# Attention in 64-query blocks with a split step order, first MLP started inside it, second MLP in 512-token blocks

### What does this kernel compute?

```python
scores = (q @ k.T) / sqrt(64) - slope[h] * dist      # dist = n_local for a global key outside the window
scores = where(is_global | (0 <= rel < n_local), scores, -1e9)
a = exp(scores - max); a = a / (sum(a) + 1e-9)
x = (a @ v), heads side by side                      # 1536 x 512
h = x @ w_in                                         # first MLP
solu = h * exp(h - max(h)) / (sum + 1e-9)
x = ((solu - mean) / sqrt(var + 1e-6) * g_ln) @ w_out
h = x @ w1                                           # second MLP
out = (max(h, 0) + alpha * min(h, 0)) @ w2
```

### What was edited?

In the attention a step now handles two tiles of 128 queries of a pair of heads, each cut into two blocks of 64 queries with a window of 168 keys (96 or 32 before, 8 global, the rest its own tile). A score product is 64 deep, 64 wide and has 168 columns, one for each block and head, in one quarter of the array each; the zero-padded queries are gone. The probabilities are transposed in even and odd keys (84 rows each), evacuated by ScalarE and VectorE, and a value product has 64 columns. In a step the transposes of step m - 2 come first, then the value products of step m - 3. The `up` products of the first 128 tokens stand in the last two steps, those of the next ones in the tail. GpSimd multiplies `w_out` by `g_ln` and splits it after the last normalisation, and splits x as well (VectorE did); the layer norm no longer multiplies by `g_ln`. The second MLP works on 512 tokens in blocks of 128 hidden units: `hidden(n)` has 512 columns a matmul, and `project(n - 3)` follows it. The loops are unrolled.

```diff
-    LOCAL_MAX = PREV + 1
...
+    GLOB = 8
+    HALF = P // 2
+    BEFORE = (96, 32)
+    REG = GLOB + P
+    WIN = BEFORE[0] + GLOB + HALF
+    LOCAL_MAX = BEFORE[0] + 1
+    STEPS = UNITS // 2
+    PER_PAIR = TILES // 2
+    ROWS = WIN // 2
+    RING = 4
+    PR = 6
...
+    CT = 512
+    CGROUPS = TOK // CT
+    CPER = CT // GT
+    CTILES = CT // P
+    BLOCKS = CGROUPS * K2
+    LAG_D = 3
+    GRING = 4
+    QUARTERS = 4
+    QF = F2 // QUARTERS
+    SPL = 512
...
+            def load_v(u):
+                par = u % 2
+                wait(sp, pv_done, PER_PAIR * (u - 1))
                 for j in range(2):
-                    sp.dma_start(vcur[:, par, :, j, :], v_h[2 * u + j, :, :, :]).then_inc(v_in[par], 16)
-                    sp.dma_start(vprev[0:PREV, par, 1:TILES, j, :],
-                                 v_h[2 * u + j, GLOB:P, 0:TILES - 1, :]).then_inc(v_in[par], 16)
-                    sp.dma_start(vprev[PREV:P, par, 1:TILES, j, :],
-                                 v_h[2 * u + j, 0:GLOB, 0:1, :].to_broadcast([GLOB, TILES - 1, D]))\
-                      .then_inc(v_in[par], 16)
+                    vj = v_two[2 * u + j, :, :, :]
+                    glob = vj[0:GLOB // 2, 0:1, :].to_broadcast([GLOB // 2, TILES, P])
+                    for dst, before, cur in zip(vw, BEFORE, (HALF, P)):
...
+            def split_out(n):
+                if n == 0:
+                    pool.wait_ge(vec_in, 32)
+                if n == 6:
+                    pool.wait_ge(pv_done, STEPS)
+                pool.wait_ge(wo_in[n * PARTS // K1], 16)
+                nc.gpsimd.tensor_scalar(wo_raw[:, n, :], wo_raw[:, n, :], gcol[:, n:n + 1], 1.0, ALU.mult, ALU.mult)\
+                    .then_inc(whi_done, 1)
+                splits[0] += 1
+                pool.wait_ge(whi_done, splits[0])
+                split(woh[:, n, :], wol[:, n, :], wo_raw[:, n, :], wo_ready)
...
+            def split_x(g, m):
+                toks = slice(GT * g, GT * (g + 1))
+                part = slice(GT * (g % CPER), GT * (g % CPER + 1))
+                ks = slice(2 * m, 2 * m + 2)
+                split(xh[:, g // CPER, ks, part], xl[:, ks, toks], xT[:, ks, toks], xs_ready)
...
+            IN_AT = {5: 0, 6: 1, 8: 2, 9: 3, 11: 4, 12: 5, 14: 6, 15: 7}
+            X_AT = 16
+            for m in range(STEPS):
+                normalise(m)
+                if m in IN_AT:
+                    split_in(IN_AT[m])
+                if X_AT <= m < X_AT + 2 * GROUPS // B:
+                    if m == X_AT:
+                        pool.wait_ge(x_ready, STEPS // B)
+                    split_x((m - X_AT) // 2, (m - X_AT) % 2)
+            for n in range(K1):
+                split_out(n)
...
+                split_w1(n)
+            for g in range(GROUPS):
+                pool.wait_ge(x2_evac, 2 * (g + 1))
+                for m in range(2):
+                    split_x(g, m)
+            pool.wait_ge(x2_done, 2 * GROUPS)
+            for f in range(K2):
+                split_w2(f)
+                if f == K2 // 2 - 1:
+                    split_w1(QUARTERS - 1)
...
-            def scores(u, par, i):
...
-                wait(pe, max_done, n - 1)
-                lo, at0 = (P, GLOB) if i == 0 else (0, REG * i - PREV)
-                for j in range(2):
-                    last = nc.tensor.matmul(sps[i % 2][:, WIN * j + lo:WIN * (j + 1)],
-                                            qz[:, par, j, P * i:P * (i + 1)],
-                                            kT[:, par, at0:at0 + WIN - lo], start=True, stop=True)
+            def scores(m):
+                u, i0 = divmod(2 * m, TILES)
+                par = u % 2
+                pe.wait_ge(qT_ready, m + 1)
+                pe.wait_ge(kT_ready, m + 1)
+                if m == 0:
+                    pe.wait_ge(zeros_ready, 1)
+                wait(pe, max_done, 2 * m)
+                for e in range(2):
+                    i = i0 + e
+                    for c in range(2):
+                        at0 = REG * (i + 1) - BEFORE[c]
+                        for j in range(2):
+                            dims = slice(D * j, D * (j + 1))
+                            last = nc.tensor.matmul(sps[e][j][HALF * c:HALF * (c + 1), :],
+                                                    qT[dims, par, P * i + HALF * c:P * i + HALF * (c + 1)],
+                                                    kT[dims, par, at0:at0 + WIN], start=True, stop=True)
                 last.then_inc(s_done, 1)
...
+            def transposes(m):
+                pe.wait_ge(pn_ready, m + 1)
+                wait(pe, p0_evac, m)
+                wait(pe, p1_evac, m)
+                for h, done in enumerate((t0_done, t1_done)):
+                    for e in range(2):
+                        for j in range(2):
+                            last = nc.tensor.transpose(ptps[h][0:ROWS, e, j, :], pr[:, (2 * m + e) % PR, j, h:WIN:2],
+                                                       ident[:, :])
+                    last.then_inc(done, 1)
...
+                wait(pe, x_ready, m - 1)
+                pe.wait_ge(p0_evac, m + 1)
+                pe.wait_ge(p1_evac, m + 1)
+                for e in range(2):
+                    i = (2 * m + e) % TILES
+                    for c in range(2):
+                        cols = slice(HALF * c, HALF * (c + 1))
+                        for h, pT in enumerate((pT0, pT1)):
+                            for j in range(2):
+                                last = nc.tensor.matmul(ops[m % 2][D * j:D * (j + 1), e, cols],
+                                                        vw[c][0:ROWS, par, i, j, D * h:D * (h + 1)],
+                                                        pT[0:ROWS, m % 2, e, j, cols], start=(h == 0), stop=(h == 1))
                 last.then_inc(pv_done, 1)
-            def pair(u, par, occ, prev_occ, next_occ, first=False, last=False):
-                for i in range(TILES):
-                    n = TILES * u + i
-                    scores(u, par, i)
-                    if not first:
-                        values(n - LAG_V, i, 1 - par, prev_occ)
-                    if not (first and i < LAG_T):
-                        transposes(n - LAG_T, (i - LAG_T) % TILES)
-                    if i <= 3 and not last:
-                        qk_transposes(u + 1, 1 - par, next_occ, i)
...
-            for n in range(UNITS, UNITS + LAG_V):
-                values(n - LAG_V, (n - LAG_V) % TILES, 1, PAIRS // 2 - 1)
-                if n - LAG_T < UNITS:
-                    transposes(n - LAG_T, (n - LAG_T) % TILES)
-                if n == UNITS + 1:
-                    pe.wait_ge(max_done, UNITS)
-                    pe.wait_ge(wlo_done, N_IN)
-                if 1 <= n - UNITS <= KD:
-                    up(0, 0, 0, parts=range(n - UNITS - 1, n - UNITS))
-            pe.wait_ge(pt_evac, UNITS)
-            up(0, 1, 0)
-            pe.wait_ge(x_ready, UNITS)
-            pe.wait_ge(wlo_done, NA)
...
+            qk_transposes(0)
+            qk_transposes(1)
+            for m in range(STEPS):
+                scores(m)
+                if m >= 2:
+                    transposes(m - 2)
+                if m >= 3:
+                    values(m - 3)
+                if m == 0:
+                    qk_transposes(2)
+                elif m == 1:
...
+                if m == STEPS - 2:
+                    pe.wait_ge(qT_ready, STEPS)
+                    pe.wait_ge(kT_ready, STEPS)
+                    pe.wait_ge(wi_ready, 2 * KD)
+                    up(0, 0, parts=range(0, 2))
+                if m == STEPS - 1:
+                    up(0, 0, parts=range(2, 4))
+            values(STEPS - 3)
+            transposes(STEPS - 2)
+            pe.wait_ge(max_done, UNITS)
+            up(0, 1, parts=range(0, 2))
+            values(STEPS - 2)
+            transposes(STEPS - 1)
+            up(0, 1, parts=range(2, 4))
+            up(1, 0)
+            values(STEPS - 1)
+            pe.wait_ge(p0_evac, STEPS)
+            pe.wait_ge(p1_evac, STEPS)
+            ln_transposes(0, 0)
+            up(1, 1)
+            ln_transposes(0, 1)
+            pe.wait_ge(x_ready, STEPS)
+            pe.wait_ge(wo_ready, K1)
+            down(0)
...
-            def g_product(g, parts):
-                for fb in parts:
-                    wait(pe, gw_done, K2 // 2 * g + fb - 3)
-                    for f in range(2 * fb, 2 * fb + 2):
-                        for kk in range(KD):
-                            for w, x in ((w1h, x2h), (w1h, x2l), (w1l, x2h)):
-                                last = nc.tensor.matmul(gps[fb % 4][:, GT * (f % 2):GT * (f % 2 + 1)],
-                                                        w[:, kk, P * f:P * (f + 1)], x[:, kk, :],
-                                                        start=(kk == 0 and w is w1h and x is x2h),
-                                                        stop=(kk == KD - 1 and w is w1l))
-                    last.then_inc(g_done, 1)
...
```

(263 more changed lines are left out.)

615 lines of the change are left out of this document (251 added, 364 removed).

### What does the profiler show before the change?

One profiled execution on the slowest core, in us unless ns is written; L12 is line 12 of the kernel. 1 busy time (PEld: TensorE's weight loads), 2 busy tenths in 40 slices (PEclk: granted clock), 3 DMA queues, 4 the chain that ended last, 5 costly groups with the idle time before them and its releaser, 6 DMA issues.

```text
span 566.2 us, 9737 instructions
## 1 busy us (share of the span) xinstructions
PE 531.7 (94%) x3528; PEld 467.4 (83%) x3528; DVE 337.0 (60%) x829; ACT 176.9 (31%) x450; POOL 138.2 (24%) x174
## 2 busy tenths in 40 slices
PE   3889999999459999999999899999999999999997
PEld 3767777767349899898999779989989989988986
DVE  3888777647998989797834915604703622630630
ACT  1689999952022222212214401101201201200200
POOL 4278778974940000000005900000000000000000
PEclk7799999999679999999999999999999999999999
DMA  9637776307000000001600000000000000000000
GB/s 165 152 89 161 166 162 178 90 3 296 0 1 0 1 2 1 0 0 43 254 1 1 0 20 20 2 19 19 0 19 19 0 19 19 0 17 20 0 0 37
DMA packets 55074, 28.23 MB, mean 50 GB/s; under 512 B 49408, under 2 KB 49408, under 8 KB 54528
## 3 DMA queue, kind: packets, MB, share of 16 engines
q1 hardware_dynamic: 54752, 27.81, 18.2%
q10 hardware_dynamic: 288, 0.00, 0.0%
HBM read 24.66 MB, written 3.15 MB: 49 GB/s over the span
## 4 chain that ended last, share of the span: by engine, by line
PE 83%; DVE 11%; issue 3%; ACT 2%; POOL 0%; DVEq 0%; ACTq 0%; POOLq 0%
PE bank L580 22%; PE bank L594 21%; PE bank L531 12%; PE bank L507 10%; PE bank L403 5%; PE bank L426 4%; PE bank L413 4%; DVE gl L1130 2%; DVE corr L1051 2%; PE bank L520 2%; PE bank L390 1%; ACT pr L625 1%; DVE rstd L1054 1%; DVE gw L1121 1%; DVE gw L1125 1%
## 5 line engine op out<-in xcount | busy, mean ns | idle before, releaser
L580 PE MATMUL bank<-x2h,w1h 128*128 128x256 f32 x384 | 108.9, 284 | 0.5 <-DVE gw L1125 0.5
L1121 DVE SCALAR_TENSOR_TENSOR gw<-bank,acol 128x512 f32<-128x512 f32 x48 | 33.2, 691 | 127.7 <-PE bank L580 126.9
L580 PE MATMUL bank<-x2h,w1l 128*128 128x256 f32 x384 | 108.7, 283 | 0.0
L580 PE MATMUL bank<-x2l,w1h 128*128 128x256 f32 x384 | 108.7, 283 | 0.0
L594 PE MATMUL bank<-w2h,gh 128*128 128x512 f32 x192 | 75.0, 391 | 2.2 <-DVE gl L1130 2.2
L594 PE MATMUL bank<-w2l,gh 128*128 128x512 f32 x192 | 74.8, 390 | 0.0
L594 PE MATMUL bank<-w2h,gl 128*128 128x512 f32 x192 | 74.7, 389 | 0.0
L580 PEld LDWEIGHTS bank<-x2h,w1h 128*128 128x128 f32 x384 | 73.7, 192 | 0.9 <-DVE gw L1125 0.7
L580 PEld LDWEIGHTS bank<-x2l,w1h 128*128 128x128 f32 x384 | 73.7, 192 | 0.2
L580 PEld LDWEIGHTS bank<-x2h,w1l 128*128 128x128 f32 x384 | 73.7, 192 | 0.0
L779 ACT ACTIVATE gh<-gw 128x512 fp32r<-128x512 f32 x48 | 30.3, 632 | 105.2 <-DVE gw L1125 105.2
(11 more groups left out here) (107 smaller groups left out, 953.7 us busy)
## 6 DMA issues: line engine op xcount, KB each, us to landing
w_raw<-in_moe_w_in SPq DMA_DIRECT2D x4, 1024.0 KB, 7.8
w_raw<-in_moe_w_out SPq DMA_DIRECT2D x4, 1024.0 KB, 9.3
qraw<-in_q SPq DMA_DIRECT2D x16, 192.0 KB, 4.5
kraw<-in_k SPq DMA_DIRECT2D x16, 192.0 KB, 4.8
vcur<-in_v SPq DMA_DIRECT2D x16, 192.0 KB, 2.9
out<-ostg SPq DMA_DIRECT2D x12, 256.0 KB, 2.0
wi_raw<-in_moe_w_in SPq DMA_DIRECT2D x4, 512.0 KB, 4.6
wo_raw<-in_moe_w_out SPq DMA_DIRECT2D x4, 512.0 KB, 4.4
```

The costliest lines, as they stand in the source:

```text
L580: last = nc.tensor.matmul(gps[fb % 4][:, GT * (f % 2):GT * (f % 2 + 1)], w[:, kk, P * f:P * (f + 1)], x[:, kk, :], start=(kk == 0 and w is ...
L1121: nc.vector.scalar_tensor_tensor(dst, src, 0.0, acol[:, 2 * fb:2 * fb + 2].unsqueeze(2).to_broadcast([P, 2, GT]), ALU.min, ALU.mult).then_ ...
```

### How long did it take before?

| | |
|---|---|
| median of 3 runs | 566.71 us (566.56 to 568.52) |
| profiled execution, its own time | 567.99 us |
| span of its profile | 566.2 us |
| mean granted TensorE clock | 0.973 |
| busy: TensorE matmul, weight load | 531.7 us (94%), 467.4 us (83%) |
| busy: VectorE, ScalarE, GpSimd | 337.0, 176.9, 138.2 us |

### What was predicted before the run?

TensorE was taken to bound all three stages, except VectorE's layer norm between attention and the first `down`. Sum: 566.7 - 13 (hand-over, attention's 2 included) - 7.4 - 4 (second MLP) = 542 us; predicted 541, range 522 to 558.

### Faster or slower?

New time over old: 1.0205, so slower.

The changed kernel took 579.96 us (median of 4 runs, 576.59 to 581.12) against 567.56 us for the kernel before (4 runs): a ratio of 1.0205, 95% interval 1.0172 to 1.0238. It is 12.4 us slower. Its profiled execution took 581.12 us with a span of 579.3 us.

What follows compares the result with a forecast made beforehand.

Steps and rivals of the forecast that it cites:

- The attention: Attention steps of two tiles: 3.7 to 4.7 us each, 4.1 likely, now 4.2; about 2 us gained over 24 steps.
- shrinks and stays hidden: In the attention steps, VectorE's and ScalarE's work was claimed to get smaller and stay hidden; no separate size given.
- The slower outcome: Attention: small products do not overlap, value products cost 80 ns each; step 5.5 us, 31 us lost, 575 us; slower 0.06.
- The hand-over: First group's `up` to first `down`: `up` ends near 123 us, chain about 33 us, `down` near 155, 13 us sooner.
- The second MLP: Second MLP: 576 matmuls of 512 columns (227 ns) instead of 1152 of 256 (120 ns) save 7.4 us.
- vanished waits: Second MLP before 326 us: waits for the low part, while second weights are still being split, go, saving 4 us.

### Why was the prediction wrong?

It named 541 us (its own terms add up to 542) and a faster kernel; the kernel took 579.96 us, 2.05% slower than before. The main cause is a wait that the order of the work on ScalarE makes in every attention step. TensorE may transpose the next queries only when ScalarE has evacuated the last ones, and ScalarE does that last in its step, after the four exponentials of the scores that TensorE has just made. So one step is a ring: it runs scores, maximum, exponentials, evacuation of x, of the probabilities, of the queries, and only then begins the next; TensorE needs 3.44 us for its products and a step takes 4.94 us at full clock. Up to the first `up` product of the first MLP, TensorE stood idle for 29.6 us, against 2.7 before, and that is more than the 14 us by which its products became shorter. With nothing but that evacuation moved to the head of ScalarE's step the kernel took 546.9 us, 33.0 us less; 24 us of it is TensorE's idle time, and 8 us is products that ran less often at half clock, for which the cause is open.

Point by point:

- The attention was forecast at 4.1 us a step, a gain of about 2 us. Measured are 5.2 us a step on average: 22 steps in 115.0 us, where 102.1 stood. The step that failed is the sentence that VectorE's and ScalarE's work "shrinks and stays hidden". It does shrink; ScalarE is busy 21.5 of the 40 us from 60 to 100. But I compared busy times and never followed one buffer around the ring. An engine that is busy half the time can still set the pace if what others wait for stands last in its order. The products were sized too long, which would have made the kernel faster than forecast: 16 short score entries took 0.73 us (forecast 0.9 to 1.3), 32 value entries 1.1 us (1.3 to 1.9), and all products of a step 3.44 us (3.7 to 4.7).
- The slower outcome that I thought most likely, 575 us, came near the size by luck. It rested on small products that do not overlap and 80 ns a value entry. Measured are 34 ns, and the cause was a wait, not a product.
- The sum had no term for the clock. The granted clock was 0.87 from the first scores to the first `up` of the changed kernel and 0.98 before, and 8 of 22 score rows ran at half clock. It is not shown that the gaps did this: with the values put back ahead of the transposes the gaps stayed at 1.43 us, yet the clock was 0.96 and 2 score rows ran at half clock; with the splits of w1 spread, which leaves the attention as it was, it was 0.92 with 5 such rows; with the gaps gone it was 0.93 with 2.
- The announced order, transposes ahead of values, costs less than the wait: put back, the kernel took 570.4 us, 9.5 us less, with the gap of a full-clock step unchanged. A step at half clock took 5.5 instead of 6.4 us, because there the values end last and ScalarE still has everything to do behind them (it idles 0.74 us for them). Most of the 9.5 us is that fewer steps ran at half clock, and why is open.
- The hand-over: from the end of the first `up` to the first `down` product I forecast 33 us instead of 39, and it took 33.6 (142.3 to 175.9), only that it began 13 us later and not 6 earlier. The length is right partly by luck. I expected the same work on VectorE beside a busy GpSimd, with 2.4 us for a Newton operation; the rows show 0.4 to 1.3 us, beside GpSimd's shorter operations, and a VectorE that is busy 26.0 of the 33.6 us where it was busy 35.8 of 39.0. The splits of `w_out` took 22.4 us, not 27, and ended 12 us ahead of the first `down`.
- The second failure: I looked at GpSimd only as far as that first `down`. In the kernel before, GpSimd had nothing to do between the first and the second `down` (0.00 us busy). After, `w_out` and x are split where w1 was, and w1 comes behind them, 21 us of work that falls beside the layer norm of the second group. There the first operation of a Newton step, on one column, took 1147 ns on average instead of 219, and the second `down` came 35.9 us after the first, not 24.8. With the w1 splits spread over three groups it was 26.2 us and the kernel took 567.8 us. The Trainium skill, page "SBUF — State Buffer", section "SBUF: two separate sides", says that VectorE and GpSimd share one pair of ports as an exclusive lock: whichever starts first keeps it for its whole instruction and the other waits. VectorE needs the pair in a two-port mode, or with two SBUF inputs while GpSimd's operation reads SBUF. The traces agree. The two Newton operations, with two SBUF inputs, go from 0.22 to 2.3 us and from 0.16 to 0.95, and the first of them ends at 182.9 together with GpSimd's subtraction; the final scaling goes from 0.81 to 2.98, while the operations with one SBUF input on single columns stay at 0.15.
- The second MLP: the 7.4 us for longer matmuls came (226.7 ns for 512 columns against 120 for 256, in the row of 2.72 us for 12). The further 4 us for vanished waits did not, and the term was too large: TensorE had idled only 2.7 us there. After, GpSimd splits the last x just before the first block of w2, which is ready only near 323.8 us, so the first `project` waits 1.9 us and then runs largely at half clock (4.58 us instead of 2.72). The wait stood in the other four variants too, the half clock did not (3.0 us). The stretch from the second `down` to the end fell by 5.6 us, not 11.4.

The design is sound: with the two misplaced pieces moved it took 538.6 us, 5.1% faster than the kernel before. That this is close to the forecast 541 us is partly luck, since the terms differ: the first `down` then starts 25.7 us earlier (forecast 13), the second follows it 1.8 us later than before (forecast nothing), and the rest is 7.1 us shorter (forecast 11.4). What was wrong was the faith that its orders were free.

### What carries over to other kernels?

When products get shorter, write down for one step the order on every engine and follow each single buffer around: product, evacuation, next product. If the evacuation stands behind work that depends on this step's own products, the step is the length of that ring, however low the busy shares are; put the evacuation of what has long been ready first. And when work moves to GpSimd, look where its whole queue ends up, and what VectorE does at that moment.

### What did the runs show of the hardware?

- Float32 products that are 64 deep and 64 wide, one in each quarter of the array, overlap: 16 entries of 168 columns took 0.73 us, 46 ns each. On the whole array 4 entries of 256 columns took 0.96 us, 240 ns each, which for 168 columns would be about 158 ns (an estimate by columns from these rows). The Trainium skill, page "TensorEngine Tiling (Array Packing)", section "Key Properties", says that tiles work in parallel, and that a change of tiling mode drains the engine. The first agrees. Of the second the rows between scores, transposes and values show no idle time; a cost inside a row would not be seen.
- Value entries of 64 columns and 84 rows deep took 34 ns against about 75 ns for 128 columns and 128 rows: the halved columns cost nothing extra.
- Beside a float32 subtraction of GpSimd on 128x1024, which takes 2.4 us, a VectorE operation on one column with two SBUF inputs took 2.3 us instead of 0.22. The same kind of operation with one input stayed at 0.15.
- The number of attention steps at half clock differs with the order of the products and from execution to execution of the same attention: 8 and 5 of 22 score rows with one order, and 2 with the values first and the same gaps of 1.43 us. So these runs do not show that the gaps bring the clock down.
